# Attention ahead of two expert layers: the prefix over segments moved to GpSimd, a second buffer for the rotations, and another order of the preparation

**Profiler page.** How to read it: one execution, slowest core, us unless ns; L and a number is a source line. 1 busy time by engine, 2 the same in 40 slices (tenths; PEclk the granted TensorE clock), 3 DMA queues, 4 the chain that set the end, 5 groups by cost and what they waited for, 6 DMA issues and landing times.

```text
span 2776.0 us, 50004 instructions
## 1 busy us (share of the span) xinstructions
PE 2437.3 (88%) x22031; PEld 2156.0 (78%) x22031; DVE 1604.4 (58%) x2476; ACT 920.1 (33%) x1485; POOL 252.5 (9%) x199
## 2 busy tenths in 40 slices
PE   2366665656799999999999999999999999999999
PEld 1355555555678888689999999998999999999898
DVE  6999999899788888763344333333333333333333
ACT  3244433443489899721111111112111111111111
POOL 0000000000056656400000000000000000000000
PEclk8566665667799999999999999999999999999999
DMA  2012220221250000010000000000000000000001
GB/s 73 9 36 62 62 56 8 85 62 45 57 176 1 1 1 1 29 40 1 23 23 1 23 23 23 1 23 23 1 23 23 1 23 23 23 1 23 1 12 57
DMA packets 62280, 82.03 MB, mean 30 GB/s; under 512 B 27504, under 2 KB 44144, under 8 KB 62064
## 3 DMA queue, kind: packets, MB, share of 16 engines
q1 hardware_dynamic: 62064, 78.83, 9.0%
HBM read 64.67 MB, written 14.16 MB: 28 GB/s over the span
## 4 chain that ended last, share of the span: by engine, by line
PE 76%; DVE 16%; issue 4%; ACT 3%; DMA 1%; SPq 0%; POOL 0%; DVEq 0%; ACTq 0%
PE bank L867 23%; PE bank L869 23%; PE bank L868 23%; DVE W L459 5%; DVE KQ L459 3%; DVE entry L459 2%; ACT W L655 1%; PE bank L393 1%; DVE blk L591 1%; PE bank L342 1%; DVE TOT L459 1%; DMA entry<-in_a_im 1%; DVE QK L459 1%; PE bank L406 1%; PE bank L429 1%
## 5 line engine op out<-in xcount | busy, mean ns | idle before, releaser
L1238 ACT ACTIVATE Hh<-bank 128x512 fp32r<-128x512 f32 x384 | 230.3, 600 | 1307.1 <-PE bank L869 1307.1
L1186 DVE SCALAR_TENSOR_TENSOR Hl<-bank,Hh 128x512 fp32r<-128x512 f32 x384 | 265.6, 692 | 519.9 <-ACT Hh L1238 519.5
L867 PE MATMUL bank<-W2h,Hh 128*128 128x384 f32 x1536 | 514.3, 335 | 0.0
L869 PE MATMUL bank<-W2h,Hl 128*128 128x384 f32 x1536 | 514.1, 335 | 0.0
L868 PE MATMUL bank<-W2l,Hh 128*128 128x384 f32 x1536 | 513.6, 334 | 0.0
L1202 DVE SCALAR_TENSOR_TENSOR acc<-bank,Pw,acc 128x384 f32<-128x384 f32 x336 | 207.5, 618 | 412.7 <-PE bank L869 411.9
L869 PE MATMUL bank<-x_rest,W1l 128*128 128x512 f32 x960 | 374.8, 390 | 0.0
L868 PE MATMUL bank<-x_rest,W1h 128*128 128x512 f32 x960 | 374.6, 390 | 0.0
L867 PE MATMUL bank<-x_rest,W1h 128*128 128x512 f32 x960 | 373.8, 389 | 0.0
L867 PEld LDWEIGHTS bank<-W2h,Hh 128*128 128x128 f32 x1536 | 288.4, 188 | 3.1
L868 PEld LDWEIGHTS bank<-W2l,Hh 128*128 128x128 f32 x1536 | 288.3, 188 | 3.1
(11 more groups left out here) (159 smaller groups left out, 3618.0 us busy)
## 6 DMA issues: line engine op xcount, KB each, us to landing
entry<-in_moe_w SPq DMA_DIRECT2D x32, 768.0 KB, 5.6
x_rest<-x_store SPq DMA_DIRECT2D x10, 768.0 KB, 12.8
entry<-in_a_re SPq DMA_DIRECT2D x8, 576.0 KB, 7.1
entry<-in_a_im SPq DMA_DIRECT2D x8, 576.0 KB, 5.5
entry<-in_q SPq DMA_DIRECT2D x8, 576.0 KB, 6.8
K<-in_k SPq DMA_DIRECT2D x8, 576.0 KB, 8.3
Vs<-in_v SPq DMA_DIRECT2D x8, 576.0 KB, 6.6
x_store<-yh SPq DMA_DIRECT2D x16, 288.0 KB, 3.5
```

The source lines that it names most:

```text
L867: pe.matmul(out, ah, bh, start=first, stop=False)
L869: return pe.matmul(out, al, bh, start=False, stop=last)
L1186: ve.scalar_tensor_tensor(out=Hl[hb][:, f, :], in0=bank[f][:, :], scalar=0.0, in1=Hh[hb][:, f, :].bitcast(F32), op0=ALU.max, op1=ALU.subtr ...
L1238: ac.activation(Hh[hb][:, f, :], bank[f][:, :], ACT.Relu).then_inc(A.sem, A.tick("hidden_high", u, n, f))
```

**Old kernel.**

| what | value |
|---|---|
| median of 3 runs | 2776.75 us |
| the profiled execution: its own time, its span | 2777.28 us, 2776.0 us |
| VectorE (DVE) busy, share of the span | 1604.4 us, 58% |
| TensorE (PE) busy, share of the span | 2437.3 us, 88% |
| DVE, PE, ScalarE (ACT), GpSimd (POOL) busy in the 80 us from 220 to 300 us | 73.10, 52.73, 33.24, 0.00 us |
| TensorE's granted clock in the same 80 us, share of full speed | 0.65 |
| one unit to the next (the last product of the decay totals, DEC, at 256.46 and 344.82 us) | 88.4 us |
| last unit's first addition into `states` after its output began | about 760 us |

**Task.**

```python
mag = np.sqrt(a_re * a_re + a_im * a_im)
scale = np.minimum(mag, 0.999) / (mag + 1e-06)
a_re_n, a_im_n = (a_re * scale, a_im * scale)
for t in range(S):
    new_re = ar * S_re - ai * S_im          # ar, ai: a_re_n, a_im_n of step t
    new_im = ar * S_im + ai * S_re
    S_re, S_im = (new_re + kv, new_im)      # kv: outer product of k[t] and v[t]
    y[:, :, t] = np.einsum('bhd,bhde->bhe', q[:, :, t], S_re)
x = _moe_ref(x=y in token order, ...)       # 3072 x 384 -> 2048 -> 384, rational activation
return _moe2_ref(x=x, ...)                  # 8 experts, 384 -> 1024 -> 384
```

**Modification.** Four things at once. VectorE's five doubling steps over the segments, with the copy out of TensorE's bank before and the shift into `EX` behind, go: ScalarE takes the copy, GpSimd the five steps and the shift. The rotations get a second buffer (`a_odd`), so that `a` of a unit is loaded one unit earlier. The first two steps of a preparation (squares on ScalarE, their sum on VectorE) are taken in the last steps of the unit two before it (`WEAVE_AHEAD`). TensorE transposes the segments ahead of the decays. `WEAVE_NATURAL` has new numbers.

```diff
-WEAVE_NATURAL = (2, 1, 1, 2, 2, 4, 5, 6, 2, 3, 2, 1)
+WEAVE_NATURAL = (1, 1, 3, 2, 8, 1, 2, 1, 1, 1, 4, 3, 1)
+WEAVE_AHEAD = (0, 0, 0, 0, 0, 0, 0, 0, 0, 0, 0, 0, 0, 1, 0, 1)
...
-def woven(main, *others):
+def woven(main, *others, ahead=None):
...
                 next(other, None)
+        for _ in range(WEAVE_AHEAD[k] if ahead and k < len(WEAVE_AHEAD) else 0):
+            next(ahead)
...
+        a_odd = sb(st, "a_odd", [P, 2 * NAT])
...
+        def rotation(u):
+            return (a_odd[:, :] if u % 2 else entry[:, 0:2 * NAT]).rearrange("p (c n) -> p c n", c=2)
...
             def natural(u):                                  (TensorE)
-                for _ in range(9):
-                    yield
+                for _ in range(16):
+                    yield
+                pe.wait_ge(V.sem, V.at("group_products", u))
+                pe.sem_inc(passed, 1)
+                for c in range(2):
+                    pe.matmul(bank[7][0:HD, c * P:(c + 1) * P], PG[:, c, NGRP, :], ident[:, :],
+                              is_transpose=True, start=True, stop=True).then_inc(T.sem, T.tick("segments", u))
+                yield
                 pe.wait_ge(A.sem, A.at("decay_twice", u))
...
-                pe.wait_ge(V.sem, V.at("before_segment", u))
+                pe.wait_ge(G.sem, G.at("before_segment", u))
...
             def natural(u):                                  (VectorE)
...
-                ve.wait_ge(T.sem, T.at("segments", u))
-                copy(X0[:, :, :, :].rearrange("p c h s -> p (c h s)"), bank[7][0:HD, 0:2 * P])
-                settle()
-                x = X0
-                for dist in DIST:
-                    cmul(x[:, :, :, dist:], x[:, :, :, 0:NSEG - dist], both(x[:, 0, :, dist:]), both(x[:, 1, :, dist:]),
-                         tk1[:, :, :, dist:], tk2[:, :, :, dist:])
-                    yield
-                copy(EX[:, :, :, 1:].rearrange("p c h s -> p (c h) s"),
-                     x[:, :, :, 0:NSEG - 1].rearrange("p c h s -> p (c h) s"), "before_segment", u)
-                yield
+                for _ in range(len(DIST) + 1):
+                    yield
...
             def natural(u):                                  (ScalarE)
-                ac.wait_ge(L_a.sem, L_a.at("a", u))
+                ac.wait_ge(L_a[u % 2].sem, L_a[u % 2].at("a", u))
                 if u == 0:
                     ac.wait_ge(V.sem, V.at("constants"))
+                else:
+                    ac.wait_ge(V.sem, V.at("k_turned", u - 1, 1))
...
+                for _ in range(8):
+                    yield
+                ac.wait_ge(T.sem, T.at("segments", u))
+                if u:
+                    ac.wait_ge(G.sem, G.at("before_segment", u - 1))
+                copy(X0[:, :, :, :].rearrange("p c h s -> p (c h s)"), bank[7][0:HD, 0:2 * P], "segments_out", u)
+                yield
...
         def gpsimd_attention():
...
+            for u in range(NU):
+                po.wait_ge(A.sem, A.at("segments_out", u))
+                for dist in DIST:
+                    x, y = X0[:, :, :, 0:NSEG - dist], X0[:, :, :, dist:]
+                    t1, t2 = tk1[:, :, :, dist:], tk2[:, :, :, dist:]
+                    tt(t1, x, both(y[:, 0]), ALU.mult)
+                    tt(t2, x[:, ::-1], both(y[:, 1]), ALU.mult)
+                    settle()
+                    tt(y[:, 0], t1[:, 0], t2[:, 0], ALU.subtract)
+                    tt(y[:, 1], t1[:, 1], t2[:, 1], ALU.add)
+                    settle()
+                if u:
+                    po.wait_ge(T.sem, T.at("before_segment", u - 1))
+                po.tensor_copy(EX[:, :, :, 1:].rearrange("p c h s -> p (c h) s"),
+                               X0[:, :, :, 0:NSEG - 1].rearrange("p c h s -> p (c h) s")).then_inc(G.sem, G.tick("before_segment", u))
...
             load_v(0)
+            load_a(1)
             sp.wait_ge(V.sem, V.at("k_turned", 0, 1))
-            load_a(1)
+            load_a(2)
             load_qk(1)
...
                     sp.wait_ge(V.sem, V.at("k_turned", u + 1, 1))
+                if u + 3 < NU:
+                    load_a(u + 3)
                 if u + 2 < NU:
-                    load_a(u + 2)
                     load_qk(u + 2)
```

More of the change, by code:

```diff
@@ L112, in build @@
     T, V, A, G = count("tensor_done"), count("vector_done"), count("scalar_done"), count("gpsimd_done")
-    L_const, L_a, L_qk, L_v = (count(n, 16) for n in ("consts_loaded", "a_loaded", "q_and_k_loaded", "v_loaded"))
+    L_const, L_qk, L_v = (count(n, 16) for n in ("consts_loaded", "q_and_k_loaded", "v_loaded"))
+    L_a = [count(f"a{i}_loaded", 16) for i in range(2)]
     L_x = count("x_stored", 16)
@@ L197, in build @@
     for dst, key in ((entry[:, 0:NAT], "a_re"), (entry[:, NAT:2 * NAT], "a_im")):
-        sp.dma_start(dst, io[key][0, 0:HU].rearrange("h (g t) d -> (h g) (t d)", t=SEG)).then_inc(L_a.sem, L_a.tick("a", 0))
+        sp.dma_start(dst, io[key][0, 0:HU].rearrange("h (g t) d -> (h g) (t d)", t=SEG)).then_inc(L_a[0].sem, L_a[0].tick("a", 0))
     for dst, src in ((ident[:, :], io["ident"]), (masks[:, :, :], io["masks"]),
@@ L215, in build @@
     with ExitStack() as st:
-        C = entry[:, 0:2 * NAT].rearrange("p (c n) -> p c n", c=2)
-        re, im = C[:, 0, :], C[:, 1, :]
         Q = entry[:, 2 * NAT:3 * NAT]
@@ L241, in build @@
         KP = QK[:, 2 * NAT:4 * NAT].rearrange("p (t c d) -> p t c d", c=2, d=HD)
-        Cg = C[:, :, :].rearrange("p c (g j d) -> p c g j d", g=NGRP, d=HD)
         tot, at = {2: MT[:, :].rearrange("p (n u) -> p n u", u=2)[:, :, 1]}, 0
@@ L346, in natural @@
             def natural(u):
-                for _ in range(9):
-                    yield
[L349 to L352, removed]
-                        yield
-                for _ in range(4):
+                for _ in range(16):
                     yield
@@ L361, in natural @@
                 yield
-                for _ in DIST:
-                    yield
-                pe.wait_ge(V.sem, V.at("before_segment", u))
+                pe.wait_ge(A.sem, A.at("decay_twice", u))
+                for i in range(6):
+                    turn(u, "decay", i)
+                    if i % 2:
+                        yield
+                yield
+                yield
+                pe.wait_ge(G.sem, G.at("before_segment", u))
                 pe.sem_inc(passed, 1)
@@ L449, in tail @@
                     yield
-            for _ in natural(0):
-                pass
+            preparing = [natural(u) for u in range(NU)]
+            for _ in preparing[0]:
+                pass
+            for _ in range(sum(WEAVE_AHEAD)):
+                next(preparing[1])
             for u in range(NU):
-                woven(unit(u), (tail(u - 1) if u else iter(()), WEAVE_TAIL), (natural(u + 1) if u + 1 < NU else iter(()), LATER + WEAVE_NATURAL))
+                ending = (tail(u - 1) if u else iter(()), WEAVE_TAIL)
+                if u + 1 < NU:
+                    woven(unit(u), ending, (preparing[u + 1], LATER + WEAVE_NATURAL), ahead=preparing[u + 2] if u + 2 < NU else None)
+                else:
+                    woven(unit(u), ending)
             return tail(NU - 1)
@@ L478, in natural @@
             def natural(u):
+                C = rotation(u)
+                re, im = C[:, 0, :], C[:, 1, :]
+                Cg = C[:, :, :].rearrange("p c (g j d) -> p c g j d", g=NGRP, d=HD)
                 yield
@@ L542, in natural @@
                     ve.wait_ge(L_qk.sem, L_qk.at("q and k", u))
-                    rotation = C[:, :, cols].rearrange("p c (t d) -> p t c d", d=HD)
-                    tt(QP[:, ts], nat(Q)[:, ts].unsqueeze(2).broadcast_to([P, SEG // 2, 2, HD]), rotation, ALU.mult, "q_turned", u, part)
+                    turn_by = C[:, :, cols].rearrange("p c (t d) -> p t c d", d=HD)
+                    tt(QP[:, ts], nat(Q)[:, ts].unsqueeze(2).broadcast_to([P, SEG // 2, 2, HD]), turn_by, ALU.mult, "q_turned", u, part)
                     yield
-                    tt(KP[:, ts], nat(K[:, :])[:, ts].unsqueeze(2).broadcast_to([P, SEG // 2, 2, HD]), rotation, ALU.mult, "k_turned", u, part)
+                    tt(KP[:, ts], nat(K[:, :])[:, ts].unsqueeze(2).broadcast_to([P, SEG // 2, 2, HD]), turn_by, ALU.mult, "k_turned", u, part)
                     yield
@@ L642, in vector_attention @@
             settle()
-            for _ in natural(0):
-                pass
+            preparing = [natural(u) for u in range(NU)]
+            for _ in preparing[0]:
+                pass
+            for _ in range(sum(WEAVE_AHEAD)):
+                next(preparing[1])
             ve.wait_ge(G.sem, G.at("blocks_cleared"))
             for u in range(NU):
+                ending = (tail(u - 1) if u else iter(()), (LATER if u + 1 < NU else ()) + WEAVE_TAIL)
                 if u + 1 < NU:
-                    woven(unit(u), (tail(u - 1) if u else iter(()), LATER + WEAVE_TAIL), (natural(u + 1), WEAVE_NATURAL))
```

(27 more changed lines are left out.)

**Forecast.** VectorE was taken to bound the attention. 7 x (6.4 - 3 + 1) = 31 us, less 5 us at the start, gave 26 us, shaded to 22 us faster: 2755 us, range 2733 to 2780 us.

**After the run.** The kernel now needs 0.63% more time.

The changed kernel takes 2790.14 us (median of 5 runs, 2788.34 to 2796.67) beside 2776.02 us for the kernel before on the same chip: 1.0063 of its time, 95% interval 1.0052 to 1.0074. The profiled execution spans 2787.0 us.

What follows compares the result with a forecast made beforehand.

Steps and rivals of the forecast that it cites:

- VectorE bounds the attention: Attention, 220 to 300 us: VectorE busy 73.1 us of 80, TensorE 52.7 us; a unit takes 88.4 us.
- 6.4 us a unit leave it, 45 us in seven units: Prefix over the segments leaves VectorE's program: 6.4 us in each of seven preparations, at most 45 us off the path.
- 3 us a unit go to new waiting for TensorE in the middle steps: Middle steps of a unit: VectorE, left only its scalings, waits 3 us more a unit for TensorE.
- The case named against the forecast: Middle steps: clock stays low, VectorE waits about 8 us a unit for TensorE and GpSimd; about 2786 us; slower given 0.18.
- The earlier load of a and the squares ahead: Each unit: these two should save about 1 us of VectorE's waits for ScalarE.
- GpSimd needs 10 to 12 us and is hidden: GpSimd's prefix takes 10 to 12 us with fixed costs, hidden beside the middle steps in seven units.
- 5 us in the first preparation: Unit 0, at the start: nothing hides GpSimd's prefix, so about 5 us are lost.

**Why the prediction was wrong.**

The kernel was expected to get faster by 22 us and got slower by 0.63%, 14 us by the medians (2790.14 us beside 2776.02).

The main cause: the work taken from VectorE stood in steps of the unit where TensorE, in the new order, needs as long as VectorE did with that work. Eight steps of preparation are now bunched in the unit's step 4, and steps 5 to 9, held free for GpSimd's prefix over the segments, leave VectorE only the unit's own scalings, while TensorE has its blocks, the decays and the outputs there. From the start of the first unit to that of the last, VectorE's busy time fell by 36.2 us, its waits rose by 48.1 us and the stretch became 8.7 us longer (613.30 to 622.04). With the prefix put back on VectorE, and everything else as changed, the same stretch took 621.25 us, though VectorE had 35.4 us more to do: in this order the relief is worth nothing. A second pair says the same: with the squares no longer taken ahead, the stretch took 616.32 us with the prefix on GpSimd and 613.44 us with it on VectorE.

What the kernel lost was measured by taking two things back. The prefix on GpSimd cost 0.29% (8 us; in the traces 4.6 us, 4.0 us of them in the first preparation, which nothing hides), and the squares that ScalarE takes two units ahead cost 0.24% (about 7 us), each uncertain by nearly 0.2%. With both taken back the kernel was at 1.0017 of the time before, where the full change was at 1.0063.

Point by point, what was predicted first:

- VectorE bounds the attention, and 6.4 us a unit leave it, 45 us in seven units. The relief was about right (42.6 us less busy in the profiled executions). That it comes off the path failed: VectorE was not alone in bounding these steps. Whether it would have come off in the old order was not tested.
- Of this, 3 us a unit go to new waiting for TensorE in the middle steps. This step failed. From the first unit to the last, VectorE's waits for the small blocks and for the returning prefix rose from 9.0 to 51.2 us, 6.0 us a unit, about what had been taken off; in the unit from 254 to 345 us these waits are 8.0 us. TensorE's granted clock there was 0.50 of full speed (1.2 GHz) from 276 to 290 us, where it stood still 9.08 us for VectorE, still 0.52 from 290 to 297 us, where it was busy without a gap, and 1.00 (2.4 GHz) only from 297 to 310 us; the longest wait (2.84 us) lies before the rise, the next (2.48 us) ends 1.1 us after it. I had also not seen what the trace shows at the first of them: in TensorE's own program the last chunk state stands in front of the block that VectorE wants, and waits for sums that VectorE makes only after its eight steps.
- The case named against the forecast: the clock stays low, VectorE waits about 8 us a unit, and the kernel takes 2786 us. The time came out 4 us above that, but in part by luck: this sum kept 1 us a unit of saving for the squares, which cost 0.8 to 1.1 us a unit instead (with the prefix on GpSimd and on VectorE), and put the net of relief and waiting at 1.6 us a unit lost, where the two pairs of runs above show 0.1 and 0.4 us. The mechanism was right, and it had too little weight.
- The earlier load of a and the squares ahead save about 1 us a unit of VectorE's waits for ScalarE. Those waits did go (8.9 to 0.5 us from 90 to 680 us), but for the squares the sign of the whole was wrong. On ScalarE they stand 2.4 us in front of the copies that empty TensorE's banks; in the unit shown TensorE waited 1.86 us for those, VectorE 2.61 us for TensorE. Without them ahead VectorE's waits for the large blocks at the units' ends fell from 30.1 to 17.3 us, and the seven units took 5.7 us less. The earlier load was not tested by itself.
- GpSimd needs 10 to 12 us and is hidden, except for 5 us in the first preparation. The first preparation fits (10.4 us; 4.0 us lost against VectorE's prefix). Inside a unit it took 14.7 us. It was hidden behind TensorE, but barely: with some 4 us of TensorE's work left out of the middle steps, GpSimd took 17.9 us, TensorE waited 4.96 us for it, and the kernel was still at 1.0051. Moving that much of TensorE's work out of these steps would therefore not have brought the gain either.

Left open: the last 0.17% of the order itself, which its trace does not show, and whether any weave lets the prefix on GpSimd pay. Starting the tail of the unit before one step earlier did not: in the unit read, the middle steps got 4.3 us shorter, the first five steps 5.3 us longer, and the kernel went to 1.0106.

**What to carry to other kernels.**

Work taken from the engine that is busiest on average is worth only what the neighbours can give back at that very place: count, for the steps that will be left thin, the other engines' work and where it stands in their programs, at the lower clock level, before counting the gain. Compare busy time and waits over equal work, not over a stretch of equal length, in which one must rise as the other falls. A move to a slower engine lengthens a chain of dependences, and the room that this chain needs has to come from bunching other work; while the bunched work runs, an engine that needs what comes behind it stands still (here TensorE, 9.08 us). Work put ahead "into the gaps" of one engine must not stand in front of a copy that frees another engine's bank.

**What the runs showed of the hardware.**

GpSimd's operations on two inputs in SBUF were held up beside VectorE's: a pair of 48x124 took 0.85 us while VectorE stood idle and 2.28 us beside a scaling (96x1536, two inputs in SBUF), and two of the three scalings beside such operations took 1.92 and 1.95 us in place of 1.75, the third 1.75. Between two scalings a pair of 48x120 took 0.84 us, as in the first preparation (0.83). The prefix as a whole went from 10.4 to 14.7 us, and to 17.9 us (288.39 to 306.27) in the run where part of TensorE's work was left out and the scalings came closer together. The Trainium skill, "SBUF — State Buffer", section "SBUF: two separate sides", says that GpSimd and VectorE share a pair of ports, which a VectorE instruction with two SBUF inputs and a GpSimd instruction that reads SBUF take from each other for the whole instruction; the trace agrees in kind, with the numbers above. For VectorE this was small, about 0.4 us in the unit shown (two scalings, 0.2 us each); over seven units these scalings took 126.1 us, beside 122.6 us with the prefix on VectorE. For GpSimd it was 4 us in the unit shown; over the seven units it was busy 15.6 us a unit on average, beside 9.7 us in the first preparation.
